# First block maxima taken from the turned halves of the keys, and value sums moved behind the first group of queries

## The edit

The block maxima of the first batch are no longer taken from the copied keys in SBUF: VectorE reduces each turned half in PSUM over 16 columns as it arrives. One parity of the keys' positions lies in each half of the partitions, so the partial maxima of the other half are moved across the partitions (one copy on GpSimd, one on VectorE) and joined with a maximum. The copies of the first keys to SBUF are shared out anew between ScalarE and VectorE, some of them later. The first query tile is loaded and turned in two parts of 128 queries. The value sums of the first batch and the turning of the second query tile now follow the scores of group 3, in the step of group 0. The first load of a window of values is issued ahead of the second query tile instead of behind it. Banks of PSUM are dealt out anew for the first eight halves.

```diff
@@ -122,6 +122,8 @@
         probs = carve(3 * HP * KEYS).rearrange("p (s h c) -> p s h c", s=3, h=HP)
+        k_half = carve(2 * HP * NS).rearrange("p (r h n) -> p r h n", r=2, h=HP)
+        k_other = carve(HP * NS).rearrange("p (h n) -> p h n", h=HP)
         pT = sb("pT", [P, 2, HP, P])
@@ -161,7 +163,7 @@
         def bank_number(n):
-            return (4, 5, 6, 3)[n % 4] if n < 2 * len(FIRST_TURNS) else 4 + n % 2
+            return FIRST_BANKS[n] if n < len(FIRST_BANKS) else 4 + n % 2
@@ -191,6 +193,9 @@
         k_summed = sem("k_summed")
+        k_half_max = sem("k_half_max")
+        k_shifted = [sem(f"k_shifted{i}") for i in range(2)]
+        q_first_in = sem("q_first_in")
         q_copied = sem("q_copied")
@@ -265,6 +270,9 @@
         START = FIRST_TURNS + [("v", n) for n in range(NTILE)]
+        FIRST_BANKS = [4, 5, 6, 7, 4, 5, 3, 2]
+        FIRST_QUERIES = ("q", 0, 0)
+        PART = P // 2
@@ -311,8 +319,12 @@
             if b:
-                return [(k_copied, 3 * NTILE + NK * (b - 1) + 2 * t + r + 1)]
-            return [(k_copied, 3 * t + 2 + r)] + ([(k_odd_copied, t + 1)] if r else [])
+                return [(k_copied, 7 + NK * (b - 1) + 2 * t + r + 1)]
+            if t == 0:
+                return [(k_copied, 2 * r + 2)]
+            if t == 1:
+                return [(k_copied, 7), (k_odd_copied, 1)] if r else [(k_copied, 6)]
+            return [(k_odd_copied, 2 * r + 3)]
@@ -329,7 +341,12 @@
                 rows = {"q": q, "k": k, "v": v}[kind][b, :, t * TILE:(t + 1) * TILE, :]
-                if by_parity(kind, b, t):
+                if tiles[m] == FIRST_QUERIES:
+                    for part, signal in enumerate((q_first_in, nat_in[m % NAT])):
+                        sp.dma_start(split_nat[m % NAT][part * PART:(part + 1) * PART],
+                                     rows[:, part * P:(part + 1) * P].rearrange("h (p r) d -> p r h d", r=2)
+                                     ).then_inc(signal, 16)
+                elif by_parity(kind, b, t):
                     sp.dma_start(split_nat[m % NAT], rows.rearrange("h (p r) d -> p r h d", r=2)
@@ -372,7 +389,7 @@
                      for m in range(len(tiles))]
-            loads += [by_need(max(g - VS + 1, -1), g + 1, "values", g) for g in range(N_G)]
+            loads += [by_need(max(g - VS + 1, -1), g + 1 if g else 0, "values", g) for g in range(N_G)]
             for _, _, what, n in sorted(loads, key=lambda load: (load[0], load[1], load[2] == "tile", load[3])):
@@ -463,14 +480,15 @@
                     pool.wait_ge(scores_ready, g - KS + 1)
-                if g < KS:
-                    for signal in keys_copied(0, 0, 1):
+                ks = window_start(i)
+                t = (ks + TK - 1) // TILE
+                if b == 0 and (i == 0 or t > (window_start(i - 1) + TK - 1) // TILE):
+                    for signal in keys_copied(0, t, 1):
                         pool.wait_ge(*signal)
-                elif i == 0 or g == KS:
+                if b > 0 and i == 0:
                     pool.wait_ge(k_summed, HP * NTILE * (b + 1))
...
                     place_summaries(g)
-                ks = window_start(i)
                 nc.gpsimd.tensor_copy(k_win[:, g % KS, :, 0:TK], kT[b % 2][:, :, ks:ks + TK]).then_inc(win_ready, 1)
@@ -505,10 +523,16 @@
-            for g in range(KS):
-                gather_keys(g)
+            gather_keys(0)
+            pool.wait_ge(win_ready, 1)
+            pool.wait_ge(k_half_max, 2 * NTILE - 1)
+            nc.gpsimd.tensor_copy(k_other[0:D], k_half[D:P, 0]).then_inc(k_shifted[0], 1)
+            pool.wait_ge(k_shifted[0], 1)
+            gather_keys(1)
             pool.wait_ge(k_summed, HP * NTILE)
-            for g in range(KS):
+            place_summaries(0)
+            gather_keys(2)
+            for g in range(1, KS):
                 place_summaries(g)
@@ -574,9 +598,15 @@
                         continue
+                    if (kind, b) == ("k", 0):
+                        continue
                     act.wait_ge(qk_ready, turned[half] + 1)
                     bank = qk_bank(bank_of[half])
-                    if by_parity(kind, b, t):
+                    if half[:3] == FIRST_QUERIES:
+                        nc.scalar.mul(q_T[:, 0, :, r * P:(r + 1) * P].rearrange("p h (c s) -> p h c s", s=2),
+                                      bank.rearrange("p h (s c) -> p h s c", s=2).rearrange("p h s c -> p h c s"),
+                                      SCALE).then_inc(q_copied, 1)
+                    elif by_parity(kind, b, t):
                         if kind == "k":
@@ -584,10 +614,13 @@
                         nc.scalar.mul(q_T[:, n % 2, :, r:TILE:2], bank, SCALE).then_inc(q_copied, 1)
-                    else:
-                        for i in range(2 if r == 0 else 1):
-                            nc.scalar.copy(kT[b % 2][r * D:(r + 1) * D, :, t * TILE + i:(t + 1) * TILE:2],
-                                           bank[i * D:(i + 1) * D]).then_inc(k_copied, 1)
+
+            def first_keys(t, r, i):
+
+                act.wait_ge(k_half_max, 2 * t + r + 1)
+                bank = qk_bank(bank_of["k", 0, t, r])
+                nc.scalar.copy(kT[0][r * D:(r + 1) * D, :, t * TILE + i:(t + 1) * TILE:2],
+                               bank[i * D:(i + 1) * D]).then_inc(k_copied, 1)
@@ -631,20 +664,23 @@
+            for r in range(2):
+                for i in range(2):
+                    first_keys(0, r, i)
+            first_keys(1, 0, 0)
             take_halves(-1)
+            first_keys(1, 0, 1)
+            first_keys(1, 1, 0)
             exponentials(0)
-            copy_value_sums(0)
             exponentials(1)
-            take_halves(0)
             for g in range(N_G):
...
                     exponentials(g + 2)
-                if g > 0 and g % NG == 0:
+                if g % NG == 0:
                     copy_value_sums(g)
-                if g >= 1:
-                    take_halves(g)
+                take_halves(g)
@@ -816,14 +852,10 @@
                     kind, b, t, r = half
-                    if kind == "k" and b == 0 and r == 1:
-                        dve.wait_ge(qk_ready, turned[half] + 1)
-                        nc.vector.tensor_copy(kT[0][r * D:(r + 1) * D, :, t * TILE + 1:(t + 1) * TILE:2],
-                                              qk_bank(bank_of[half])[D:P]).then_inc(k_odd_copied, 1)
                     if kind == "k" and r == 1:
...
                             dve.wait_ge(*signal)
-                        if b == 0 or t == NTILE - 1:
+                        if t == NTILE - 1:
                             block_maxima(b, t, 0, HP)
@@ -883,13 +915,41 @@
-            take_keys(-1)
+            def half_maxima(t, r):
+
+                dve.wait_ge(qk_ready, 2 * t + r + 1)
+                nc.vector.reduce_max(k_half[:, r, :, t * (TILE // BLOCK):(t + 1) * (TILE // BLOCK)],
+                                     qk_bank(bank_of["k", 0, t, r]).rearrange("p h (n j) -> p h n j", j=BLOCK // 2),
+                                     AX_X).then_inc(k_half_max, 1)
+
+            def first_keys(t, r, i):
+
+                dve.wait_ge(qk_ready, 2 * t + r + 1)
+                nc.vector.tensor_copy(kT[0][r * D:(r + 1) * D, :, t * TILE + i:(t + 1) * TILE:2],
+                                      qk_bank(bank_of["k", 0, t, r])[i * D:(i + 1) * D]).then_inc(k_odd_copied, 1)
+
+            def join_maxima(r):
+                at = slice(r * D, (r + 1) * D)
+                dve.wait_ge(k_shifted[r], 1)
+                nc.vector.tensor_tensor(k_sum[at, 0], k_half[at, r], k_other[at], ALU.max
+                                        ).then_inc(k_summed, HP * NTILE // 2)
+
+            for t in range(NTILE):
+                for r in range(2):
+                    half_maxima(t, r)
+            dve.wait_ge(k_half_max, 2 * NTILE)
+            nc.vector.tensor_copy(k_other[D:P], k_half[0:D, 1]).then_inc(k_shifted[1], 1)
+            join_maxima(0)
+            join_maxima(1)
+            first_keys(1, 1, 1)
             max_and_bias(0)
             max_and_bias(1)
+            first_keys(2, 0, 0)
             invert_total(0)
-            copy_value_sums(0)
+            first_keys(2, 0, 1)
             max_and_bias(2)
             invert_total(1)
+            first_keys(2, 1, 0)
             for g in range(N_G):
@@ -898,7 +958,9 @@
                     invert_total(g + 2)
-                if g > 0 and g % NG == 0:
+                if g == 0:
+                    first_keys(2, 1, 1)
+                if g % NG == 0:
                     copy_value_sums(g)
@@ -991,7 +1053,7 @@
                 for _ in range(times):
-                    mm(psum[:, 7, :], idle[:, 0:P], idle[:, 0:TOKENS], start=True, stop=True)
+                    mm(psum[:, 1, :], idle[:, 0:P], idle[:, 0:TOKENS], start=True, stop=True)
@@ -1003,14 +1065,16 @@
                 if kind == "k":
-                    return keys_copied(b, t, r)
```

(34 more changed lines are left out.)

## The program it belongs to

```python
B, H, S, D = q.shape          # 2, 8, 768, 64
block, window = (32, 16)
nb = S // block
k_sum = k.reshape(B, H, nb, block, D).max(axis=3)
v_sum = v.reshape(B, H, nb, block, D).mean(axis=3)
scores_l = scale * np.matmul(q, k.transpose(0, 1, 3, 2))
mask_l = np.abs(pos[:, None] - pos[None, :]) < window
scores_s = scale * np.einsum('bhsd,bhnd->bhsn', q, k_sum) + np.log(block)
a = softmax(np.concatenate([np.where(mask_l, scores_l, -1e9), scores_s], axis=-1))
attn = np.matmul(a, np.concatenate([v, v_sum], axis=2))
# x = attn as (1536, 512); y = (silu(x @ w_gate) * (x @ w_val)) @ w_out
# out = (P(y @ w_in) / Q(y @ w_in)) @ w_out2, P and Q polynomials
```

## Where the time went without the edit

| | before |
|---|---|
| time, median of 3 runs | 641.63 us (640.83 to 641.67) |
| profiled execution: own time, span in the profile | 641.32 us, 639.2 us |
| PE busy | 625.1 us (98%) |
| DVE, ACT, POOL busy | 384.7, 354.8, 361.8 us |
| granted TensorE clock over the span (share of full speed) | 1.0 |
| HBM read, written | 31.98 MB, 3.15 MB |

### Profiler output for the unedited kernel

The page is one execution under the profiler, slowest core; times in us unless marked ns, Lnnn a source line. Parts: engine busy times, 40 slices in busy tenths (PEclk is TensorE's granted clock), DMA queues, the critical chain, the costliest instruction groups (busy, mean ns, idle before and its releaser), DMA issues.

```text
span 639.2 us, 10288 instructions
## 1 busy us (share of the span) xinstructions
PE 625.1 (98%) x3718; PEld 510.8 (80%) x3719; DVE 384.7 (60%) x596; ACT 354.8 (56%) x723; POOL 361.8 (57%) x304
## 2 busy tenths in 40 slices
PE   7989999999999999999999999999999999999998
PEld 4776768888888888888888887888888888888886
DVE  4787742222242222242222269999889988888886
ACT  5987732222232222232222368887787777887775
POOL 4756844444444444444444456777777666677663
PEclk9999999999999999999999999999999999999999
DMA  9999896000000000000000050000010000100001
GB/s 247 213 213 215 232 387 278 1 0 0 0 1 0 0 0 0 0 0 0 0 0 0 20 211 0 3 1 0 1 66 2 1 0 2 43 24 0 1 2 66
DMA packets 56180, 35.61 MB, mean 56 GB/s; under 512 B 38224, under 2 KB 48464, under 8 KB 55632
## 3 DMA queue, kind: packets, MB, share of 16 engines
q1 hardware_dynamic: 56144, 35.13, 19.1%
HBM read 31.98 MB, written 3.15 MB: 55 GB/s over the span
## 4 chain that ended last, share of the span: by engine, by line
PE 87%; DVE 5%; DMA 3%; POOL 2%; ACT 1%; issue 1%; SPq 0%; DVEq 0%; ACTq 0%; POOLq 0%
PE psum L1127 16%; PE psum L1129 16%; PE psum L1128 16%; PE psum L1210 6%; PE psum L1212 6%; PE psum L1211 6%; PE psum L1100 5%; PE psum L1102 5%; PE psum L1101 5%; DMA raw<-in_moe_w_val 1%; PE psum L1088 1%; DMA arena<-in_v 1%; PE psum L1070 1%; DMA arena<-in_q 1%; PE psum L1035 1%
## 5 line engine op out<-in xcount | busy, mean ns | idle before, releaser
L1127 PE MATMUL psum<-xh,w_in 128*128 128x512 f32 (+1 forms) x480 | 187.3, 390 | 1.1 <-ACT arena L632 0.8
L1128 PE MATMUL psum<-xl,w_in 128*128 128x512 f32 (+1 forms) x480 | 186.8, 389 | 0.0
L1129 PE MATMUL psum<-xh,w_in 128*128 128x512 f32 (+1 forms) x480 | 186.8, 389 | 0.0
L479 POOL TENSOR_TENSOR w_o<-raw,w_o 128x512 fp32r<-128x512 f32 x84 | 108.7, 1295 | 118.4 <-ACT w_o L661 85.8
L878 DVE TENSOR_TENSOR arena<-psum,arena 128x512 f32<-128x512 f32 x36 | 24.9, 691 | 189.8 <-PE psum L1129 189.8
L479 POOL TENSOR_TENSOR w_in<-raw,w_in 128x1024 fp32r<-128x1024 f32 x35 | 83.9, 2397 | 73.3 <-ACT w_in L608 73.3
L1127 PEld LDWEIGHTS psum<-xh,w_in 128*128 128x128 f32 x480 | 90.1, 188 | 20.6 <-POOL w_in L479 1.2
L1129 PEld LDWEIGHTS psum<-xh,w_in 128*128 128x128 f32 x480 | 90.1, 188 | 18.7
L1128 PEld LDWEIGHTS psum<-xl,w_in 128*128 128x128 f32 x480 | 90.1, 188 | 18.6
L661 ACT CAST w_o<-raw 128x512 fp32r (+1 forms) x36 | 22.4, 624 | 125.8 <-PE psum L1102 125.8
L556 POOL TENSOR_TENSOR arena<-arena 128x512 f32<-128x512 f32 x48 | 62.3, 1298 | 44.0 <-ACT arena L735 44.0
(11 more groups left out here) (91 smaller groups left out, 1007.6 us busy)
## 6 DMA issues: line engine op xcount, KB each, us to landing
arena<-in_v SPq DMA_DIRECT2D x24, 192.0 KB, 5.9
arena<-in_moe_w_in SPq DMA_DIRECT2D x1, 4096.0 KB, 19.9
raw<-in_moe_w_out SPq DMA_DIRECT2D x1, 3072.0 KB, 12.2
out<-raw SPq DMA_DIRECT2D x12, 256.0 KB, 2.2
arena<-in_k SPq DMA_DIRECT2D x4, 512.0 KB, 5.7
raw<-in_moe_w_out SPq DMA_DIRECT2D x4, 512.0 KB, 9.4
raw<-in_moe_w_out SPq DMA_DIRECT2D x1, 2048.0 KB, 11.8
raw<-in_q SPq DMA_DIRECT2D x3, 512.0 KB, 6.5
```

Of the source, the lines that this page charges most:

```text
L479: nc.gpsimd.tensor_tensor(dst[LO], src, dst[HI].bitcast(F32), ALU.subtract).then_inc(lo_done, 1)
L1127: mm(bank, wh, xh[:, m, tok], start=(m == 0), stop=False)
L1128: mm(bank, wh, xl[:, m, tok], start=False, stop=False)
L1129: last = mm(bank, wl, xh[:, m, tok], start=False, stop=(m == KT - 1))
```

## Timing with the edit

The kernel needs nearly the same time, 0.38% more.

The changed kernel takes 643.73 us (median; 642.18 to 645.55) where the kernel before, run beside it, takes 641.38 us (640.17 to 642.22): a ratio of 1.0038, 95% interval 1.0025 to 1.0052. It is slower by 2.35 us. The forecast was 642.2 us in a range of 639.4 to 644.2 us: the side is right and the range holds the time, but the size is too small (2.35 us instead of some 0.6 us).

The account below looks back on a forecast made before the run. The start was held bound by the first-keys-to-first-scores chain and by loads (queue 94.6% busy over 75 us). Earlier scores mostly given back, third query tile 0.9 us later, less slack: 0.6 us slower, 642.2 us; range 639.4 to 644.2 us.

Parts of the forecast that it names:

- The first scores at 12.0 us instead of 14.30 us: Start of kernel: reductions taken without the key copies were to bring the first scores at about 12.0 us, not 14.30 us.
- The reductions in PSUM: First key chain: six reductions of a half, near 0.7 us each, 4.2 us, replacing copy and reduction pairs of 5.8 us.
- the joining: First key chain: three small steps that join the partial maxima, estimated at 0.6 us.
- about 2 us earlier: First key chain: the new reductions were to start this much sooner, since they need no copy first.
- The gain given back: TensorE after group 3's scores: moved work and late key copies leave group 1's probabilities at most 0.6 us earlier, about 20.3 us.
- The load of the third query tile issued at 18.0 us, landing at 22.5 us: Load queue: the load waits for group 3's scores, may take 4.5 us, and lands at 22.5 us against 21.6 us.
- dense behind that: TensorE after the start: held to be dense, so a shift of the start should reach the end nearly whole.
- some later slack takes: After the third query tile: slack was to take a little of the 0.9 us delay, leaving 0.6 us slower.
- The strongest way to the other side: Start: third query tile lands in time from a drained queue, earlier scores carry through, about 640.0 us; chance of faster 0.28.
- the 4.5 us of the forecast: Load queue: time the third query tile's load may take with less queued ahead, against 5.36 us before.

## Review

### Why the kernel became slower, and what of the prediction held

The main cause is a hole in the load queue. The third query tile is loaded into the place of the first value tile, so its load may start only when TensorE has made that tile's sums; the change moved the sums behind the scores of group 3, and the queue, which issues in a fixed order, stood 5.8 us for them instead of 1.1 us. From 18 to 22 us it moved 84 GB/s instead of 220, and 0.64 MB were missing by 26 us, worth 3.0 us at the 214 GB/s of the stretch behind. That the place is what matters is shown by two kernels that differ in nothing else: the changed kernel with idle matmuls in TensorE's waits took 643.22 us (ratio to the kernel before 1.0042, 1.0028 to 1.0056), and with a place of its own for that tile besides 641.74 us (1.0013, 1.0003 to 1.0023). Without the idle matmuls the own place gave 642.71 us (1.0022), and the value sums put back alone 642.40 us (1.0013), instead of the changed kernel's 1.0038. With only the value sums and the second query tile moved late in the kernel before, it took 648.03 us (1.0098).

How the hole reaches the end can be followed in the two profiles, before and after. The tile and weight loads behind it are issued 2.5 to 4.1 us later all the way to 60 us, while TensorE starts the scores of the groups 4 to 16 between 1.77 us earlier and 1.34 us later than before. The load of one dense weight (`w_val`) is issued 3.94 us later, GpSimd's first step on that weight comes 3.55 us later, and the first dense matmul 3.55 us later:

```profile
52.22 0.30 PE L1051 MATMUL psum<-masks,pick 64*64 64x240 bf16 x4
...
56.03 0.54 SPq L359 DMA_DIRECT2D raw<-in_moe_w_val  x1
...
65.03 0.73 POOL L492 TENSOR_TENSOR w_in<-raw,w_in 128x256 fp32r<-128x256 f32 x1 [0.39 <-ACT w_in L617]
```

```profile
51.97 0.70 PE L1124 MATMUL psum<-masks,pick 64*64 64x240 bf16 x4
...
59.97 0.54 SPq L376 DMA_DIRECT2D raw<-in_moe_w_val  x1
...
68.58 0.73 POOL L510 TENSOR_TENSOR w_in<-raw,w_in 128x256 fp32r<-128x256 f32 x1
```

The first row of each is the start of the scores of group 14. In the changed kernel GpSimd's own work on a group's keys, done at 68.52 us, was as late as the weight (cast by 68.49 us); the chain of waits behind that work goes back to a load of the second batch's values, issued at 48.23 us instead of 45.17 us. No run tried these later waits one by one.

Point by point:

- The first scores at 12.0 us instead of 14.30 us: they came at 13.02 us. The reductions in PSUM cost what was said (four took 2.60 us), the joining more (one copy of 0.40 us and two maxima of together 0.54 us, where 0.6 us were said). What was mis-sized is the start "about 2 us earlier", since no copy comes first: the copies were already counted among what is removed, and VectorE's first work on the keys began at 6.83 us instead of 6.88 us (the rows below, before and after). ScalarE's copy of the first queries, which the prediction did not count, ended last (TensorE stood 0.82 us), but it added little, as the summaries were in place only at 12.88 us.

```profile
6.88 0.69 DVE L821 COPY arena<-psum 64x512 f32<-64x512 f32 x1 [4.59 <-PE psum L1035]
```

```profile
6.83 0.69 DVE L921 TENSOR_REDUCE arena<-psum 128x32 f32<-128x512 f32 x1 [4.54 <-PE psum L1108]
```

- The gain given back, since the value sums and the second query tile now stand in TensorE's way: right, and more than was given. Group 1's probabilities were said to be turned at 20.3 us and were turned at 22.39 us, behind a 0.96 us wait for a bank that a late key copy held. But removing this wait gained nothing: with the copy moved ahead and other banks the kernel took 644.08 us (1.0040), as TensorE then waited for no bank but stood 1.94 us for the load.
- The load of the third query tile issued at 18.0 us, landing at 22.5 us: the right mechanism, mis-sized. It was issued at 19.54 us and took 5.02 us, so that the tile was turned 2.94 us later than before (24.61 against 21.67 us), where 0.9 us were forecast.
- The forecast took the delay of this tile for the delay of the end, as TensorE is "dense behind that", less what "some later slack takes". This step failed. TensorE had made group 3's scores early, at 18.15 us instead of 22.26 us, and by the scores of group 4 it was only 0.60 us late (25.19 against 24.59 us); the 3.55 us at the dense layers came later, from the loads. With the value sums put back TensorE turned that tile even later, at 25.83 us (it waited 2.92 us for a bank and ran at half its clock from 22 to 26 us), and the kernel was still 1.2 us nearer to the kernel before. By the rows above, what reaches the end is the lateness of the load queue; its share was 94.6% over the first 75 us before and 88.6 to 98.7% in the other kernels. That the bytes missing by 26 us give the size is not shown so well: they were worth 1.6 to 5.2 us in seven kernels whose medians lay 1.14 to 6.77 us above, with the order right but for one pair.
- The strongest way to the other side, earlier scores that carry through to 640.0 us, was not seen: even with the tile's own place and TensorE's waits filled the kernel took 641.74 us (1.0013, interval 1.0003 to 1.0023).
- That the side was right is in part luck. The forecast of 642.2 us is a loss under 0.2%; a loss above that had a chance of 0.35, less than the 0.37 of no difference; and the loss was to reach the end by TensorE's wait for one tile, which is not the way that it took.

A second, smaller cost was not forecast. TensorE's wait for the first exponentials, which the value sums used to fill, now stands empty, and the granted clock can fall behind it: in the kernel with a place of its own for the tile it was 0.50, the lower of its two levels, 1.2 GHz, from 18 to 22 us, after a wait of 1.91 us. The Trainium skill, TensorE: Matmul & The Clock Gate, section "HAM oscillation — how this bites in real kernels", describes a clock that falls in waits for loads. This trace agrees in that the clock fell behind a wait, but the wait was for ScalarE and shorter than those described there. Over whole executions the mean granted clock of the changed kernel was 0.995 to 0.997 in 7 of 10, while the kernel before, run beside the experiments, stood at 0.999 to 1.0 in 41 of 43. Filling the wait with idle matmuls kept the clock at 1.00 in the profiled execution and at 1.0 in 3 of 6, but alone brought nothing (643.22 us, 1.0042): the clock is not the main cause. What goes with it can be read from executions of one kernel: in each of the five kernels that ran at both, the median of the executions below 0.999 is the longer one, by 0.7 to 1.0 us in four of them (changed 643.74 against 642.78 us, own place 642.71 against 642.04, filled 643.78 against 642.76, own place and filled 642.00 against 641.14) and by 2.0 us in the fifth, where one execution alone was at full clock.

Open: the remaining 0.13% with the sums put back, or with the tile's own place and the waits filled. The clock seems to be a part of it: with the sums put back it fell in all 12 executions, and with the place and the filled waits the 8 executions at 0.999 or more have a median of 641.14 us, only 0.65 us above the kernel before (640.49 us). Some 0.35 MB are missing there too by 26 us; which part of the change holds these loads back (the first value window issued ahead of a query tile, the query tile in two loads, the next key tile that waits for the second value tile) was not tried.

### What to carry to other kernels

Work that only reads a buffer also hands it back. Before moving such work later to clear another engine's path, look for the load that waits for this buffer and for what stands behind it in the same queue; if the queue is busy over 90% of the stretch, count, as a first estimate, the bytes that it will not move while it stands, not the wait of the engine that first notices. And when work that filled a wait is moved, look at what fills the wait afterwards: here an empty one let the clock fall.

### What the runs showed of the hardware beyond this

How long the load of the third query tile (512 KB) took depended on when it was issued, and an emptier queue made it little quicker. From issue to landing it took 5.36 us before, 5.02 us in the changed kernel after 2 us at 71 GB/s, and 4.64 us in the kernel before with the sums late, after some 4 us at 3 GB/s. With its own place and the waits filled it was issued 2.02 us earlier than before, at 14.25 us, but took 8.97 us and landed at 23.22 us, later than the 21.63 us of the kernel before. So the 4.5 us of the forecast were nearly what an all but idle queue gave, and an earlier issue was not an earlier landing. The rows are from the chain of waits of these last two kernels:

```profile
21.63 4.64 DMA arena<-in_q
```

```profile
14.25 8.97 DMA raw<-in_q
```

The granted clock of TensorE fell to half behind a wait of 1.91 us (kernel with a place of its own for the tile) and stood at 0.54, 0.50 and 0.50 in the stretches 16 to 18, 18 to 20 and 20 to 22 us, though TensorE was busy for 5.6 of these 6 us. In the changed kernel's profiled execution waits of 1.72 and 0.63 us in the same stretch left it at 1.00; in the kernel with the key copies moved ahead waits of the same 1.72 and 0.63 us were followed by 0.54 from 18 to 20 us. So the length of these waits alone does not tell whether the clock falls.
